# Keys' product in token halves, a broadcast multiply for the values, and a new order on four engines

## The diff under test

The product of keys and state is issued as two matmuls of 64 tokens in place of one of 128, so that with the two row halves four quadrants of the array are addressed. The multiply of the values by RES is a two-tensor multiply with a broadcast one-number tensor in place of a multiply by an immediate. The orders of the issues on TensorE, VectorE, ScalarE and GpSimd are changed.

```diff
@@ -75,7 +75,7 @@
         kn = sb("kn", [128, G * PAIRS, 2, HALF])
         kst = sb("kst", [128, 2, G * H, D])
         spare = sb("spare_a", [128, G * H])
-        tiny = sb("tiny", [128, 1])
+        tiny, res = sb("tiny", [128, 1]), sb("res", [128, 1])
         bv = sb("bv", [128, G * DM])
         kqT = sb("kqT", [128, 2, G * PAIRS, 2, 128])
         qT = sb("qT", [128, G * PAIRS, 128])
@@ -252,7 +252,7 @@
                 pool.wait_ge(v_loaded[s % 2], s // 2 * 16 + 16)
                 if s >= 1:
                     pool.wait_ge(r0s_out, s * G)
-                nc.gpsimd.tensor_scalar(bv[:], vraw[:, s % 2, :], RES, None, ALU.mult).then_inc(bv_done, 1)
+                nc.gpsimd.tensor_tensor(bv[:], vraw[:, s % 2, :], res[:].broadcast_to([128, G * DM]), ALU.mult).then_inc(bv_done, 1)
 
             def high_part(s, g):
                 if not live(s):
@@ -277,20 +277,21 @@
                     nc.gpsimd.tensor_tensor(held(s, g), held(s, g), heads(stn, g, PAIRS), ALU.add).then_inc(st_out, 1)
 
             nc.gpsimd.memset(tiny[:], 1e-30).then_inc(tiny_set_up, 1)
+            nc.gpsimd.memset(res[:], RES).then_inc(pool_set_up, 1)
             nc.gpsimd.memset(kn[:, :, :, D:HALF], 0.0).then_inc(pool_set_up, 1)
             squares(0)
             nc.gpsimd.memset(st[:], 0.0).then_inc(pool_set_up, 1)
-            pool.wait_ge(pool_set_up, 2)
+            pool.wait_ge(pool_set_up, 3)
             pool.wait_ge(s_const, 32)
 
             for t in range(-1, NS + 2):
-                values(t - 1)
+                state_keys(t - 1)
                 high_part(t, 1)
                 keys(t + 1)
-                squares(t + 2)
                 low_part(t)
                 advance(t - 2)
-                state_keys(t)
+                values(t)
+                squares(t + 2)
                 high_part(t + 1, 0)
 
         @block.scalar
@@ -384,13 +385,13 @@
                 p_copy(t, 3)
                 pt_copy(t, 3)
                 p_copy(t, 4)
+                pt_copy(t, 4)
                 roots(t + 2)
                 o_copy(t - 1, 0)
-                pt_copy(t, 4)
                 o_copy(t - 1, 1)
                 p_copy(t, 5)
+                base_copy(t + 1, 0)
                 pt_copy(t, 5)
-                base_copy(t + 1, 0)
                 base_copy(t + 1, 1)
 
         @block.vector
@@ -505,16 +506,16 @@
                 merge(t, 1)
                 merge(t, 2)
                 resid(t - 1)
-                norms(t + 2)
                 gram(t + 1, 0)
+                solved(t - 1)
                 merge(t, 3)
-                solved(t - 1)
                 gram(t + 1, 1)
                 state(t - 1)
                 gram(t + 1, 2)
                 merge(t, 4)
                 gram(t + 1, 3)
                 base(t + 1, 0)
+                norms(t + 2)
                 merge(t, 5)
                 base(t + 1, 1)
                 inverse_norms(t + 2)
@@ -615,7 +616,7 @@
                 if s >= 1:
                     pe.wait_ge(o_out, s * G)
                 else:
-                    pe.wait_ge(pool_set_up, 2)
+                    pe.wait_ge(pool_set_up, 3)
                 for turn in range(2):
                     if turn:
                         pe.wait_ge(ks_half, s + 1)
@@ -623,7 +624,8 @@
                         for g in range(G):
                             hh = g ^ turn
                             h, rows = 2 * a + hh, slice(HALF * hh, HALF * hh + D)
-                            last = mm(bank[:, 6 + g, D * h:D * h + D], kqT[rows, u, PAIRS * g + a, 0, :], st[rows, u, PAIRS * g + a, :], start=True, stop=True)
+                            for half in (slice(0, HALF), slice(HALF, 2 * HALF)):
+                                last = mm(bank[half, 6 + g, D * h:D * h + D], kqT[rows, u, PAIRS * g + a, 0, half], st[rows, u, PAIRS * g + a, :], start=True, stop=True)
                             if a == PAIRS - 1 and turn:
                                 last.then_inc(ks_ready, 1)
                     if not turn:
@@ -709,14 +711,14 @@
             merge_y(0, 2)
             for t in range(0, NS + 2):
                 gram(t + 1, 0)
+                apply_inverse(t - 1, r1h, r1h_out, x1_ready)
                 merge_p(t, 2)
-                apply_inverse(t - 1, r1h, r1h_out, x1_ready)
                 merge_y(t, 3)
                 gram(t + 1, 1)
+                state(t - 1)
                 merge_p(t, 3)
-                state(t - 1)
+                gram(t + 1, 2)
                 merge_y(t, 4)
-                gram(t + 1, 2)
                 out_state(t - 1)
                 gram(t + 1, 3)
                 merge_p(t, 4)
@@ -728,9 +730,9 @@
                 base(t + 1, 1)
                 merge_y(t, 6)
                 ks(t)
+                merge_p(t, 6)
                 merge_y(t + 1, 1)
                 kT(t + 2, 0)
-                merge_p(t, 6)
                 kT(t + 2, 1)
                 merge_p(t + 1, 1)
                 apply_inverse(t, r0h, r0h_out, x0_ready)
```

## The computation

```python
k_n = k / (np.linalg.norm(k, axis=-1, keepdims=True) + 1e-06)
state = np.zeros((B, H, D, D), dtype=np.float32)      # B, H, S, D = 4, 8, 768, 48
for t in range(S):
    kt, vt, bt = (k_n[:, :, t], v[:, :, t], beta[:, :, t, None])
    y[:, :, t] = np.einsum('bhd,bhde->bhe', q[:, :, t], state)
    v_old = np.einsum('bhde,bhd->bhe', state, kt)
    state = state + bt[:, :, :, None] * np.einsum('bhd,bhe->bhde', kt, vt - v_old)
# then relu(x @ w_in)**2 @ w_out, then a top-1 expert of 8 per token
```

## The kernel as it stood

| quantity | value |
|---|---|
| time, median of 3 runs (lowest to highest) | 1025.41 us (1023.04 to 1025.43) |
| the profiled execution's own time | 1026.02 us |
| its span in the profile | 1024.2 us |
| TensorE, VectorE, ScalarE, GpSimd busy over the span | 931.4, 593.5, 478.4, 268.1 us |
| start of `ks` in two neighbouring steps | 153.11 and 178.44 us |

### One profiled run, no edit

How to read it: one execution, slowest core, us unless ns; L and a number is a source line. 1 busy time by engine, 2 the same in 40 slices (tenths; PEclk the granted TensorE clock), 3 DMA queues, 4 the chain that set the end, 5 groups by cost and what they waited for, 6 DMA issues and landing times. The chain is left out here.

```text
span 1024.2 us, 24731 instructions
## 1 busy us (share of the span) xinstructions
PE 931.4 (91%) x9267; PEld 792.4 (77%) x9268; DVE 593.5 (58%) x1205; ACT 478.4 (47%) x850; POOL 268.1 (26%) x249
## 2 busy tenths in 40 slices
PE   5799999999998899999999999999951799999996
PEld 3688888888787688888888888888841689889886
DVE  6688888877775576545445445455435244544543
ACT  3566666666666555444434444444320233333331
POOL 4666666666661000000000000000000123232232
PEclk9799999999998799999999999999985799999999
DMA  5123333333214596575665756756549977771250
GB/s 148 48 64 82 81 82 79 86 83 82 64 33 106 188 310 236 207 247 185 231 231 200 247 200 214 246 184 231 200 183 392 336 280 272 280 278 37 96 216 13
DMA packets 97276, 178.72 MB, mean 174 GB/s; under 512 B 7866, under 2 KB 66546, under 8 KB 97200
## 3 DMA queue, kind: packets, MB, share of 16 engines
q1 hardware_dynamic: 93968, 170.33, 49.6%
q0 software_dynamic: 2944, 6.75, 2.0%
q10 hardware_dynamic: 288, 0.56, 0.2%
HBM read 111.09 MB, written 68.92 MB: 176 GB/s over the span
## 5 line engine op out<-in xcount | busy, mean ns | idle before, releaser
L966 DVE TENSOR_TENSOR g<-r 128x512 f32<-128x512 f32 x96 | 66.5, 692 | 177.9 <-ACT r L904 177.6
L904 ACT ACTIVATE r<-bank_d 128x512 f32<-128x512 f32 x96 | 57.4, 598 | 211.9 <-PE bank_d L1015 211.9
L1369 POOL MEMSET xg<- 128x393 f32 x1 | 0.4, 428 | 452.5 <-POOLq L759 452.5
L1013 PE MATMUL bank_d<-xh,wi_l 128*128 128x512 f32 x288 | 115.0, 399 | 4.1 <-DVE wi_l L948 4.1
L1014 PE MATMUL bank_d<-xl,wi_h 128*128 128x512 f32 x288 | 113.1, 393 | 0.0
L1015 PE MATMUL bank_d<-xh,wi_h 128*128 128x512 f32 x288 | 113.1, 393 | 0.0
L1013 PE MATMUL bank_d<-gh,wo_l 128*128 128x512 f32 x288 | 112.8, 392 | 0.0
L1015 PE MATMUL bank_d<-gh,wo_h 128*128 128x512 f32 x288 | 112.1, 389 | 0.0
L1014 PE MATMUL bank_d<-gl,wo_h 128*128 128x512 f32 x288 | 112.1, 389 | 0.0
L459 DVE TENSOR_TENSOR yh<-bank_a,ch 128x512 f16<-128x512 f32 x144 | 92.6, 685 | 29.3 <-PE bank_a L582 28.6
L330 ACT ACTIVATE P<-bank_a 128x512 f16<-128x512 f32 x120 | 65.3, 596 | 78.7 <-PE bank_a L600 78.7
(11 more groups left out here) (178 smaller groups left out, 2038.3 us busy)
## 6 DMA issues: line engine op xcount, KB each, us to landing
er<-w SPq DMA_DIRECT2D x48, 512.0 KB, 5.1
w_high<-eh SPq DMA_DIRECT2D x48, 512.0 KB, 2.6
w_low<-el SPq DMA_DIRECT2D x48, 512.0 KB, 3.8
w1h<-w_high SPq DMA_DIRECT2D x8, 1536.0 KB, 6.6
w1l<-w_low SPq DMA_DIRECT2D x8, 1536.0 KB, 10.4
w2h<-w_high SPq DMA_DIRECT2D x8, 1536.0 KB, 14.7
w2l<-w_low SPq DMA_DIRECT2D x8, 1536.0 KB, 18.8
x_rows<-row SPq DMA_DIRECT2D x24, 196.5 KB, 3.3
```

What stands on the lines that cost most here:

```text
L904: nc.scalar.activation(r[:, f % 2], bank[:, f % 4, :], ACT.Relu).then_inc(r_done, 1)
L966: nc.vector.tensor_tensor(g[:, f % 2], r[:, f % 2], r[:, f % 2], ALU.mult).then_inc(g_done, 1)
L1013: mm(dst, al, bh, start=first, stop=False)
```

## On the chip

New time over old: 0.9921, so faster.

The changed kernel takes 1017.24 us (median of 5 runs, 1016.33 to 1022.30) against 1025.41 us before; the ratio is 0.9921 with a 95% interval of 0.9904 to 0.9938. Lengths of undisturbed steps are therefore the better measure: the keys' product starts every 24.35 us, where it was 25.33. These are the usual distances; a few steps of the changed kernel took up to 24.73 us, and without the disturbed one their mean is 24.48, against 25.34 before.

A forecast was written before the change was run, and what follows sets the result against it. TensorE was taken to bound the recurrence. 1.0 us from the order plus 0.1 from the split, 1.1 us a step over about 10 steps, gave 11 us: 1025.4 - 11 = 1014 us, 8 times in 10 between 1007 and 1023.

The forecast's parts named there:

- TensorE bounds the stage and its idle time is what can be won: Recurrence: TensorE is busy 22.23 of 24 us, and idle about 1.9 us of a 25.33 us step.
- a new wait of about 0.4 us would appear before the third Gram part: TensorE in the recurrence: issuing the third Gram part ahead of a merge brings a wait of about 0.4 us.
- the easing before the fourth: TensorE's 0.89 us wait before the fourth Gram part: a merge and the state's output now lie between third and fourth.
- the merge behind the fourth Gram part: TensorE in each recurrence step: this merge starts about 1.0 us earlier in the new order, despite the new wait.
- the 0.94 us row sum taken out from ahead of the first scaling would help: VectorE in the recurrence: the new order takes the 0.94 us row sum out from ahead of the first scaling.
- VectorE's 0.85 us idle time before the third scaling: VectorE stood idle 0.85 us before scaling the third Gram part, for which the fourth part waits 0.89 us.
- nothing later in the step gives the gain back: Rest of the recurrence step, after the merge behind the fourth Gram part: the about 1.0 us gained there stays.
- the split saves 0.1 us a step: Keys' product on TensorE: 64 narrow instructions take 1.7 us plus the same extras, 0.1 us less a step.
- 27 ns for an instruction: Keys' product: estimated price of an instruction with 64 stationary columns, against about 57 ns apiece before.
- about 10 such steps give the time: Whole recurrence: first and last steps have other orders, so 1.1 us is won in about 10 steps, 11 us.
- the values' multiply is off the path: GpSimd in the recurrence: the multiply falls from 2129 ns to roughly 1.5 us and only gives GpSimd slack.
- The strongest way to the other side: Keys' product: 64 instructions at 57 ns each, 0.8 us net more a step, about 1034 us; slower by over 0.3%: 0.08.

## Looking back

### Why the prediction was right in its time and wrong in its reasons

The measured outcome, 1017.24 us against 1025.41, comes from the split of the keys' product. With the split alone put into the kernel before, the product went from 2.19 to 1.38 us, the step from 25.33 to 24.57, and the time was 1018.74 us (ratio 0.9915, interval 0.9895 to 0.9936); with the new orders and the new multiply alone it was 1025.18 us (0.9994, 0.9978 to 1.0009). The prediction said 1014 us, in a range of 1007 to 1023, from 1.0 us a step for the order and 0.1 us for the split. The step got 0.98 us shorter, of which the split is 0.77 and the order 0.18 (alone, 25.33 to 25.15 us) to 0.22 (on top of the split, 24.57 to 24.35). Two errors of opposite sign, 0.8 us too much and 0.7 too little, met in a sum that was close; that was luck.

- **That TensorE bounds the stage and its idle time is what can be won** holds. It was busy 22.23 of 24 us before, and with nothing changed but a product that is 0.8 us shorter on TensorE, the step fell by 0.76 us. Idle time could be won too: with half of VectorE's scaling of the Gram parts left out of the changed kernel, the step fell by a further 1.18 us.
- **That a new wait of about 0.4 us would appear before the third Gram part** came true, with 0.31 us. So did the easing before the fourth, where 0.89 us became 0.31.
- **That the merge behind the fourth Gram part** (a group of matmuls of the matrix inversion) **would start about 1.0 us earlier all the same** is the step that failed. From the first Gram part to that merge it took 11.03 us before and 10.85 after, in the full change and with the orders and the multiply alone. In the kernel before, parts are the lines of L553, scalings those of L439, and L600 is that merge:

```profile
160.88 1.13 PE L553 MATMUL bank_a<-kqT 64*128 64x256 f32 x8
162.31 1.65 DVE L439 SCALAR_TENSOR_TENSOR aq<-bank_a,beta,cf 128x256 f32<-128x256 f32 x4
...
166.00 1.66 DVE L439 SCALAR_TENSOR_TENSOR aq<-bank_a,beta,cf 128x256 f32<-128x256 f32 x4
...
167.80 1.14 PE L553 MATMUL bank_a<-kqT 64*128 64x256 f32 x8
...
171.91 0.64 PE L600 MATMUL bank_a<-yh,PT 128*128 128x64 f16 x16
```

In the kernel before, the third part already stood just behind its release: VectorE's second scaling ran from 166.00 for 1.66 us, to 167.66, and the part began at 167.80. Moved ahead of a merge it could only wait, and did, for 0.31 us.
- **That the 0.94 us row sum taken out from ahead of the first scaling would help** was true for 0.19 us, and the stretch gained 0.18. VectorE can't begin a scaling before TensorE's part has come through: where nothing else held it, it began 1.23 to 1.27 us after the part's start. So VectorE stood idle for 0.57 us in the row sum's place, and the first scaling started 1.24 us after the part instead of 1.43. From the first scaling to the second it took 3.69 us before and 3.70 after, as the new order has the same two pieces between them, a merge's mask of 1.28 us and the solution of 1.01 us, only swapped.
- **That VectorE's 0.85 us idle time before the third scaling**, named as the reason for the wait that the order should shorten, could be won was a misreading. It is the 1.23 us of TensorE's own part less what is left of a short copy that VectorE does meanwhile, and it is 0.85 us afterwards too. From the third part's start to the fourth's it takes 1.23 + 1.66 us and a hand-over, 3.04 us, in the old order and in the new one. A shorter scaling undoes it: at 0.88 us in place of 1.66 both waits of TensorE vanished, and the stretch fell to 10.09 us.
- **That nothing later in the step gives the gain back** holds: from the merge to the next product it took 6.53 us before and 6.52 after.
- **That the split saves 0.1 us a step** was mis-sized: it saves 0.77. The direction was right, and 27 ns for an instruction was near the 22 ns measured when only the row half alternates; that alone saves 0.29 us. The estimate priced each instruction by itself and left out that four quadrants are addressed. Alternated between column halves as well, loads follow each other at 14 ns on average instead of 52, and the product went from 2.19 to 1.42 us. The same narrow instructions with the loop over the halves outermost took 1.90 us, and the kernel 1020.91 us.
- **That about 10 such steps give the time** was near. Ten times 0.98 us is 9.8, and without its 3.2 us disturbance the changed kernel would have reached the next stage 9.6 us earlier; 8.2 us were measured. In the expert stage TensorE waits 2.9 us for an expert's weights (1.8 us with the split alone and with the orders alone, 1.6 with the halves outermost), a wait that the trace of before doesn't have, while the wait for a gather fell by 1.1 us. The prediction followed no stage behind the recurrence.
- **That the values' multiply is off the path** agrees with the traces: 2129 ns became 1472, nobody waited for it in either, and with it and the orders alone there is no measurable gain. It was not run by itself.
- **The strongest way to the other side**, narrow instructions at the old price of 57 ns for a step 0.8 us longer net, did not happen: they took 22 ns, and 14 with both halves alternating.

The Trainium skill's page "TensorEngine Tiling (Array Packing)", section Key Properties, says that tiles work independently and that loads and matmuls on different tiles can run in parallel. The runs agree for the two column halves: 14 ns from load to load with the alternation, 22 without it, on average. The page "TensorE: Matmul & The Clock Gate" of the Trainium skill, section LDWEIGHTS (loading the stationary operand), says that a load's time goes by its columns and not by its rows. The direction agrees: all three loads have 48 rows, and 128 columns took 52 ns from one to the next where 64 took 22, both with only the row half alternating. No run varied the rows.

### What to carry to other kernels

Before moving a wait in the order, compare the time at which it was released with the time at which the waiting instruction began: where the two are 0.14 us apart, as here, an earlier issue buys nothing but a visible wait. An engine's idle time in front of a consumer can be the producer's own latency; take the distance from the producer's start to the consumer's start (1.23 us here) from another place of the trace, and chain with that. For matmuls as small as these, 48 rows and 48 moving columns, it pays to try cutting the stationary side in column halves and alternating the halves from one instruction to the next; the same instructions in the other loop order won only 0.29 of 0.77 us. And follow a gain to the end of the kernel: here a later stage waited up to 2.9 us for weights that it had not waited for before.

### What the runs showed of the hardware

**Small float32 matmuls can follow each other at 14 to 15 ns on average.** In a turn of the changed product, 32 loads of 64 columns and 32 matmuls of 48 moving columns ran with 14 ns from load to load and 15 from matmul to matmul, at a granted clock of 1.00, in groups of four 7 ns apart with a new group every 55 to 59 ns. The Trainium skill's page "TensorEngine Tiling (Array Packing)", section Instruction Overhead, gives about 60 cycles of overhead for each matmul, by an estimate 25 ns at 2.4 GHz. With four quadrants in alternation the measurement is well under it, and it decides.

**A two-tensor multiply was faster on GpSimd than one by an immediate:** 1472 against 2129 ns on average for 128x768 float32, with the second operand broadcast from one number in each partition. All twelve instructions of a kernel took 2127 to 2137 ns by the immediate and 1456 to 1492 with the broadcast. No run has the immediate in the new order, where the multiply stands elsewhere; but the other two-tensor multiplies of this size took 1.47 to 1.48 us in the kernel before too, at three places of the step.

**TensorE stood still in the middle of a group of transposes, for a reason that stays open.** In the profiled execution of the changed kernel, waits by what ended them (engine, line, what it waited for, us, times, longest) in 150 to 174 us:

```profile
PEld bank_a L536 <- issue: 2.2, 1, 2.2
PE bank_a L536 <- issue: 1.9, 1, 1.9
```

After these 1.9 us the granted clock was 0.56 in 154 to 156 us and 0.59 in the 2 us after, so most of that time at 1.2 GHz and not 2.4, and groups of 16 matmuls that take 0.64 us took 1.04. Stretches of 2 us: length, busy time of TensorE, its loads, VectorE, ScalarE and GpSimd, then granted clock, DMA share and GB/s:

```profile
152.00:154.00 2.00, 0.12 (x2) 0.00 (x0) 1.12 (x2) 1.45 (x4) 2.00 (x1) 1.00 0.16 44
154.00:156.00 2.00, 1.96 (x20) 1.90 (x21) 0.00 (x0) 0.09 (x1) 2.00 (x4) 0.56 0.04 8
156.00:158.00 2.00, 2.00 (x51) 2.00 (x49) 0.00 (x0) 1.49 (x4) 2.00 (x2) 0.59 0.00 0
```

That step took 27.55 us in place of 24.35, and these 3.2 us are most of why this execution is 5 us above the median. The kernel with the halves outermost stood still for 1.1 us in the same group of the same step; the kernels with the orders alone and with the split alone did not. The profile shows no other engine that this wait was for. The kernels with the split move 59 packets of instructions where the others move 56, and the DMA share was 1.01 in the 2 us before, so a late fetch of instructions is a guess. The kernel with the split alone moves 59 packets too and did not stand still there, and no run was made to test it.
